# Order of VectorE's weight-splitting work inside an expert's slot

### What does this kernel compute?

```python
for b in range(B):
    prev_e = -1
    for s in range(S):
        fresh_e = int(np.argmax(logits[b, s]))
        if s == 0 or local_gate[b, s] < 0.5:
            e = fresh_e
        else:
            e = prev_e if prev_e >= 0 else fresh_e
        prev_e = e
        ...
        h = np.maximum(x[b, s] @ w1[e], 0.0)
        out[b, s] = p[e] * (h @ w2[e])
```

### What does the change do?

In a slot that splits weights, VectorE takes the low part of chunk 2 ahead of the first half of `hTl` and no longer behind it; chunk 3 stays behind it. ScalarE, TensorE and the loads keep their order, and no instruction is added or dropped. The same lines serve the last expert's slot, in which the chunks are the mixer's (`lo_mix`). A slot without splitting is as it was.

```diff
-                chunks(0, 2)
+                chunks(0, 3)
                 h_lo(0)
-                chunks(2, 4)
+                chunks(3, 4)
                 h_lo(1)
                 x_lo(j + 1)
                 chunks(4, CPE)
```

### What does the profiler show before the change?

One profiled execution on the slowest core, in us unless ns is written; L12 is line 12 of the kernel. 1 busy time (PEld: TensorE's weight loads), 2 busy tenths in 40 slices (PEclk: granted clock), 3 DMA queues, 4 the chain that ended last, 5 costly groups with the idle time before them and its releaser, 6 DMA issues.

```text
span 878.2 us, 14506 instructions
## 1 busy us (share of the span) xinstructions
PE 844.7 (96%) x5137; PEld 691.5 (79%) x5138; DVE 394.0 (45%) x786; ACT 334.2 (38%) x856; POOL 216.0 (25%) x322
## 2 busy tenths in 40 slices
PE   8999898978999999999999989999999999999998
PEld 4667676645787888888788768989999889999997
DVE  4777777867452625366635364121123251221211
ACT  4677777643353525355635341111112111111110
POOL 6888888825112121211222200000000000000000
PEclk9999999998999999999999999999999999999999
DMA  9789898311646614366536140001020200000100
GB/s 167 136 129 219 171 216 191 119 54 55 209 140 205 228 52 135 140 230 190 178 116 213 48 156 1 1 5 68 1 72 1 72 0 1 1 37 1 37 1 36
DMA packets 94130, 88.49 MB, mean 101 GB/s; under 512 B 63213, under 2 KB 68991, under 8 KB 94079
## 3 DMA queue, kind: packets, MB, share of 16 engines
q1 hardware_dynamic: 87835, 74.62, 31.1%
q0 software_dynamic: 3840, 12.59, 4.3%
q10 hardware_dynamic: 2404, 0.60, 0.4%
HBM read 72.31 MB, written 15.48 MB: 100 GB/s over the span
## 4 chain that ended last, share of the span: by engine, by line
PE 78%; DVE 5%; POOL 5%; DMA 4%; issue 3%; ACT 3%; ACTq 0%; DVEq 0%; POOLq 0%; SPq 0%
PE scores L1660 11%; PE scores L1661 11%; PE scores L1662 11%; PE bank L1662 6%; PE bank L1660 6%; PE bank L1661 6%; PE bank L1712 4%; PE bank L1719 4%; PE bank L1713 4%; DMA stage<-in_moe_w 2%; POOL asb L744 2%; PE scores L1524 1%; PE bank L1448 1%; ACT asb L906 1%; PE scores L1703 1%
## 5 line engine op out<-in xcount | busy, mean ns | idle before, releaser
L1371 DVE SCALAR_TENSOR_TENSOR h2l<-scores,h2h 128x384 fp32r<-128x384 f32 x72 | 40.2, 558 | 192.2 <-ACT h2h L1030 192.2
L1030 ACT ACTIVATE h2h<-scores 128x384 fp32r<-128x384 f32 x72 | 35.4, 492 | 229.8 <-PE scores L1662 229.8
L1660 PE MATMUL scores<-uTh,W 128*128 128x384 f32 x288 | 98.1, 341 | 0.0
L1661 PE MATMUL scores<-uTl,W 128*128 128x384 f32 x288 | 97.5, 338 | 0.0
L1662 PE MATMUL scores<-uTh,W 128*128 128x384 f32 x288 | 97.3, 338 | 0.0
L1662 PE MATMUL bank<-W,h2l 128*128 128x512 f32 x216 | 84.4, 391 | 0.0
L1660 PE MATMUL bank<-W,h2h 128*128 128x512 f32 x216 | 84.3, 390 | 0.0
L1661 PE MATMUL bank<-W,h2h 128*128 128x512 f32 x216 | 84.0, 389 | 0.0
L1309 DVE TENSOR_TENSOR W<-stage,W 128x1024 fp32r<-128x1024 f32 x56 | 66.8, 1220 | 23.5 <-ACT W L976 21.0
L1712 PE MATMUL bank<-W,hTh 128*128 128x512 f32 x184 | 76.3, 415 | 0.0
L976 ACT ACTIVATE W<-stage 128x1024 fp32r<-128x1024 f32 x56 | 58.0, 1055 | 48.0 <-DVE ysb L1327 24.3
(11 more groups left out here) (236 smaller groups left out, 1646.0 us busy)
## 6 DMA issues: line engine op xcount, KB each, us to landing
stage<-in_moe_w SPq DMA_DIRECT2D x56, 512.0 KB, 4.8
vl<-in_v SPq DMA_DIRECT2D x40, 128.0 KB, 3.7
qraw<-in_q SPq DMA_DIRECT2D x32, 144.0 KB, 5.4
v<-in_v SPq DMA_DIRECT2D x8, 576.0 KB
ub<-y_dr SPq DMA_DIRECT2D x18, 256.0 KB, 4.2
out<-ob SPq DMA_DIRECT2D x18, 256.0 KB, 2.7
x_dr<-xrow SPq DMA_DIRECT2D x16, 256.0 KB, 3.7
raw<-in_moe_w SPq DMA_DIRECT2D x8, 512.0 KB, 4.9
```

Source lines behind the costliest of these rows:

```text
L1030: act.activation(dst, bank[bk][:, 0:width], ACT.Relu).then_inc(relu_hi, 1)
L1371: dve.scalar_tensor_tensor(dst, bank[bk][:, 0:width], 0.0, hi.bitcast(F32), ALU.max, ALU.subtract).then_inc(bank_free, 1)
L1660: pe.matmul(ps, ah, bh, start=first, stop=False)
L1661: pe.matmul(ps, ah, bl, start=False, stop=False)
```

### How fast was the old version?

| what | before |
| --- | --- |
| median of 3 runs | 881.27 us (879.18 to 883.62) |
| the profiled execution, its own time | 879.94 us |
| its span | 878.2 us |
| TensorE matmuls busy | 844.7 us (96%) |
| VectorE busy | 394.0 us (45%) |
| ScalarE busy | 334.2 us (38%) |
| TensorE busy from 300 to 400 us (in the experts) | 99.91 of 100 us |
| mean granted TensorE clock | 0.996 |

### What did the forecast say?

TensorE was taken to bound the kernel in the experts' steady part. A gain of 0 to 1.8 us, less 0.2, taken as about 0.9 us off 881.27, gave 880.4 us, range 878.2 to 882.8.

### What happened to the run time?

About level: a run takes 0.39% less time than it did.

| what | before | after |
| --- | --- | --- |
| median of 20 runs each | 880.72 us (878.52 to 886.48) | 877.48 us (876.21 to 880.10) |
| span of the profiled execution | 878.2 us | 875.7 us |
| TensorE matmuls busy | 844.7 us | 847.7 us (97%) |
| TensorE's waits for the ReLU rows in the experts | 3.7 us, three | 0.7 us, one |

The ratio is 0.9961, with a 95% interval of 0.9948 to 0.9974: the change takes 0.39% off; by the medians 3.2 us.

What follows compares the result with a forecast made beforehand.

Steps and rivals of the forecast that it cites:

- What bounds the kernel there: Experts' steady part: TensorE is always busy, VectorE idle about half; VectorE work counts only if TensorE waits for it.
- The cost: First half of hTl slips into slack, some 2 us left; in the first splitting slot up to 0.2 us lost once.
- The lead of the loads: In splitting slots chunk 2's low part done 1.3 us sooner, chunk 3's about 0.6; chunks 6 and 7 reload sooner.
- The step that failed: TensorE's three waits for ReLU rows: each shrinks by chunk 7's 0.6 us lead, 1.8 us return; less if bandwidth-bound.
- The third wait: One of TensorE's three waits for ReLU rows, 3.7 us together, all laid to a late chunk holding up ScalarE.
- The way to the other side: Sooner loads collide with gathers and other loads, three waits double, 885.0 us; chance of over 0.5% slower 0.03.

### Why was the prediction right or wrong?

**Main cause.** The changed kernel takes 877.48 us and not 880.72 (ratio 0.9961, 0.9948 to 0.9974) because TensorE no longer waits for the ReLU rows behind the first two weight-splitting slots: 1.23 + 1.79 = 3.02 us of waits in the profile before, none after. They went because VectorE hands two stage buffers of the weights' ring back sooner, so that the loads that refill them start sooner, and land sooner by more than their lead, because they meet less of the gather of token rows that GpSimd starts in the same slot. In the second such slot the last load was issued 0.8 us sooner, now 0.80 us ahead of the gather and no longer 0.34 us behind it, and the time from its issue to its use fell from 8.4 to 5.1 us. In the first slot only the last load but one was issued sooner, by 0.5 us (0.32 us behind the gather and not 0.86); it took 4.8 us and not 6.5, and the last one, issued when it was before, 5.1 us and not 6.7. With VectorE's old order and only the gather issued later, both waits were gone too and the median was 877.30 us (ratio 0.9983, 0.9962 to 1.0004, which by itself does not exclude no change). With the new order but both buffers handed back about as late as before, waits of 1.42 and 0.64 us were there again, and the kernel took 879.10 us (ratio 0.9985, 0.9963 to 1.0007).

**What bounds the kernel there.** The prediction said that TensorE does, and that work moved on VectorE counts only where TensorE waits for it, directly or through the loads. That was right: VectorE's busy time is 394.0 us before and after, and no place was found at which TensorE gained directly from VectorE's order.

**The cost.** The prediction said that the first half of `hTl`, now written behind chunk 2, would slip into 2 us of slack, and up to 0.2 us might be lost once in the first splitting slot. With the change the slack was 2.2 us in the third splitting slot, and in the first no wait for `hTl` shows. Right, with nothing lost.

**The lead of the loads.** The prediction said that chunk 2's low part would be done 1.3 us sooner and chunk 3's 0.6 us sooner, so that their buffers are reloaded that much sooner. In the second splitting slot, in the slot's own time, the load of chunk 6 was issued 1.5 us and that of chunk 7 0.8 us sooner. In the third they were 1.3 and 0.7 us sooner. Right in kind and near in size; in the first slot the last load was not sooner at all.

**The step that failed** is the size of what returns of TensorE's three waits: "If each of the three shrinks by the 0.6 us of chunk 7's lead, 1.8 us return", and then 0.9 us taken for the likeliest. It carried the lead over one to one, and let the shared bandwidth only lower it. Measured, the lead of 0.8 us became 4.1 us at the landing in the second slot, and the two waits that the loads cause vanished whole, 3.02 us where 0.9 was taken. The ceiling was to be read from the waits themselves, and the landing of 8.4 us against a median of 4.8 us for these loads was the sign that something stretched this one. A smaller part of the miss, 0.55 us, is not the mechanism's: the forecast started from a median of three executions, 881.27 us, where twenty gave 880.72.

**The third wait.** The prediction counted it among those that a late chunk causes. It is not: it was 0.65 us before and 0.66 us after. ScalarE enters that slot late, behind the high parts of the token mixer's weights and a store that it issues at 425.77 us, and takes chunks 0 and 1 (from 427.81 to 429.82 us before) ahead of the ReLU rows. It was a miss of the same sum, hidden in the total of 3.7 us.

**Which of the two sooner loads?** Neither is needed for most of the gain if the other is there. With chunk 3's buffer handed back as late as before the kernel took 877.42 us (ratio 0.9968, 0.9956 to 0.9980), with chunk 2's 878.19 us (0.9975, 0.9959 to 0.9992), with both late 879.10 us (0.9985, 0.9963 to 1.0007). With one lead left the last load of the second slot still went out 0.2 us ahead of the gather and landed in 5.0 to 5.8 us; with both late it went out 0.34 us behind it and landed in 7.5 us. The intervals of the three times overlap. In the first slot one lead was not enough in the profiles: waits of 0.91 and 1.78 us stayed there.

**The way to the other side.** The prediction feared that the sooner loads would collide with the gathers and other loads, at 885.0 us. The collision was the right thing to look at, but it was there before the change, and the change moved most of the last loads out of it; no load of the changed kernel's first seven splitting slots that is the last of its slot took over 5.3 us.

**The other loads.** The token mixer's six loads, issued right behind the last chunk of the second slot, were another possible cause of the long landing. With them moved away and the old order kept, the landing was 6.6 us and not 8.4, and the kernel took 879.48 us (ratio 0.9993, 0.9976 to 1.0010). In the fourth and seventh slot, where none of these loads ran, landings of 7.5 and 7.4 us and waits of 0.87 and 0.65 us appeared. So the six loads seem to lengthen that one landing, by a single profile of each kernel, and are not shown to cost time by themselves.

**The clock.** The executions differ in their mean granted clock, and the slowest have the lowest, so the clock is a rival for a gain of 0.4%. It doesn't explain it. At a mean clock of 0.994 the kernel before has a median of 878.63 us in seven executions and the changed one 877.16 us in eight; at 0.992 they have 880.56 us in fifteen and 877.93 us in seven.

**What stays open.** Being just behind the gather is not by itself a late landing. In the kernel before, the last load went out 0.33 to 0.34 us behind the gather in six slots and took 8.4, 4.6, 6.7, 4.7, 4.4 and 5.9 us; TensorE lost time behind two of them. What makes it long in one slot and not in another is not shown. How the DMA engines share their time between a load and a gather was only seen as their shares, not taken apart. The old order with the later gather has too wide an interval to say how much of the 3.2 us it returns; in three of its 12 executions the kernel took over 881 us, at a granted clock of 0.985 to 0.988 where the other nine had 0.992 to 0.996, and no trace of such an execution was taken. Each account of waits and landings rests on one profiled execution of each kernel.

### What carries over to other kernels?

Where a ring of buffers is filled by large loads, the last load of a burst can be what the next stage waits for, and a lead of less than a microsecond can then be worth several, as here, if it brings the load ahead of another transfer. So a forecast has to ask what the load will no longer meet, not only how much sooner it starts, and take the ceiling from the wait that may vanish whole. Look for a landing far over the median of its kind, and see what was issued just ahead of it. And split a total of waits into its single waits before a lead is credited to each: one of these three had another cause.

### What did the runs show of the hardware that was not expected?

- A gather of 0.26 MB is issued in about 1 us, but its packets start some 3 us after that issue began (issued at 257.30 us, first packet at 260.05) and run over 1.5 to 4.5 us: in three slots of the kernel before, from 260.05 to 264.52, from 299.97 to 301.43 and from 349.25 to 352.21 us. The last loads of those slots took 8.4, 4.6 and 6.7 us. From 261 to 263 us the gather took 47.0% of the 16 DMA engines' time and the loads 36.6%, with 0.25 MB moved; from 258 to 260 us, without the gather, the loads took 89.1% and moved 0.57 MB. The Trainium skill, "DMA: Bandwidth & Descriptors", section "Queues, rings and completion order", says that each DMA engine goes round the queues with work packet by packet. By that rule, as an estimate for packets that take alike long, the loads fall to about half while the gather has packets; the trace agrees roughly, with 0.25 MB against 0.57 MB in 2 us.
- The same 512 KB load, that of chunk 6 in the first splitting slot, landed in 4.8 to 5.6 us where it was issued ahead of the gather or less than 0.4 us behind it, and in 6.5 us in all three profiles in which it was issued 0.86 us or more behind it. In other slots a load 0.34 us behind the gather landed in anything from 4.4 to 8.4 us.
- The kernel before ranged from 876.21 to 886.93 us in 35 executions, with mean granted clocks of 0.984 to 0.996, the changed one from 876.21 to 880.10 us in 20, with 0.990 to 0.996. The fastest are alike, and the three slowest of the kernel before (885.0 us and more) have its three lowest clocks, 0.984 and 0.986. So not every execution of the kernel before shows the full delay that the change takes away, and the width of its spread is in part that of the clock; which of the two leads to the other is not shown.
